# The last, short token tile of each batch spread over all 128 partitions, and smaller, reordered weight loads

### Which function is being tuned?

```python
# attention: batch 8, heads 8, 576 tokens, head size 64; 72 pooled keys
k_p = k.reshape(B, H, Sp, 8, D).mean(axis=3)
v_p = v.reshape(B, H, Sp, 8, D).mean(axis=3)
scores = scale * np.matmul(q, k_p.transpose(0, 1, 3, 2))
attn = softmax(scores)                          # over the 72 keys
x = np.matmul(attn, v_p)                        # then 4608 tokens x 512
# soft experts: 32 slots, 1024 hidden
logits = x @ phi
d = softmax over tokens(logits); slot_input = d.T @ x
slot_out[e] = np.maximum(slot_input[e] @ w1[e], 0.0) @ w2[e]
x = softmax over slots(logits) @ slot_out
# last layer
h = x @ w_in                                    # 4608 x 1024
solu = h * softmax(h)
ln = (solu - mean) / sqrt(var + 1e-06) * g_ln
out = ln @ w_out                                # 4608 x 512
```

### Which lines change?

The left tile's 64 tokens now fill 128 partitions: tokens on partitions 0 to 63 hold heads 0 to 3, and the same tokens on partitions 64 to 127 hold heads 4 to 7. The queries of the left tile are loaded in two transfers, transposed in two pieces, and the score products of two pairs run on the two halves of the array's columns. Maximum, exponential, sum and scaling of that tile work on 128 partitions and half the columns. Its logits are made from six transposed blocks rather than five, and its token weights (`dexp`) are kept in two zero-padded copies. In the weight loads, half 9 (second layer of expert 4) comes in four pieces, each behind the sums that free its place, half 12 is issued ahead of half 11, and eight transposes ahead of the last expert's second product are dropped.

```diff
--- before.py
+++ after.py
...
@@ -63,6 +63,13 @@
 BLOCKS = [min(P, PAIRS * PAIR - P * k) for k in range((PAIRS * PAIR + P - 1) // P)]
 NB = len(BLOCKS)
+
+
+LPAIRS = PAIRS // 2
+LOFF = LPAIRS * PAIR % P
+LSKIP = LPAIRS * PAIR // P
+LNB = NB - LSKIP
+LEND = LOFF + LNB * P
 GROUP = [0, 2, 3, 1]
 TINY = 1e-9
...
@@ -251,7 +260,7 @@
         def weights(e, layer):
             n = 2 * e + layer
-            return half(n % 10), sem(f"w_in{n % 10}"), {8: 32, 9: 32, 10: 16 * (1 + MC)}.get(n, 16 * (n // 10 + 1))
+            return half(n % 10), sem(f"w_in{n % 10}"), {8: 32, 9: 16 * 4, 10: 16 * (1 + MC)}.get(n, 16 * (n // 10 + 1))
         def ahead(b, par, t):
@@ -282,12 +291,24 @@
             for t in range(1, TILES):
                 step(B - 1, 1, t, False, True)
-        def head_sums(n, par, t):
-
-            return attn[0:n, par, t, :].rearrange("p (j w) -> p j w", w=PAIR)[:, :, 1:].rearrange("p j (h c) -> p j h c", c=HEAD)
-
-        def head_cols(n, par, t):
-            return head_sums(n, par, t)[:, :, :, 0:SP]
+        def tile_pairs(t):
+            return LPAIRS if t == TILES - 1 else PAIRS
+
+        def pair_rows(par, t):
+
+
+            first = LOFF if t == TILES - 1 else 0
+            return attn[:, par, t, first:first + tile_pairs(t) * PAIR].rearrange("p (j w) -> p j w", w=PAIR)
+
+        def head_sums(par, t):
+
+            return pair_rows(par, t)[:, :, 1:].rearrange("p j (h c) -> p j h c", c=HEAD)
+
+        def head_cols(par, t):
+            return head_sums(par, t)[:, :, :, 0:SP]
+
+        def per_head(stat, t):
+            return stat[:, 0:2 * tile_pairs(t)].rearrange("p (j h) -> p j h", h=2)
         def h_banks(par):
             return banks[:, 6 * par:6 * par + 2, :]
@@ -389,10 +410,11 @@
             def load_q(b, par, tiles=range(TILES)):
                 for t in tiles:
                     if t < 4:
-                        o, i = qb[par][:, t, :], q_main[:, t]
-                    else:
-                        o, i = ql[par][0:ROWS[4], :], q_left
-                    sp.dma_start(o.rearrange("p (h d) -> p h d", h=H), row(i, b)).then_inc(sem(f"q_in{par}{t}"), 16)
+                        sp.dma_start(qb[par][:, t, :].rearrange("p (h d) -> p h d", h=H), row(q_main[:, t], b)).then_inc(sem(f"q_in{par}{t}"), 16)
+                        continue
+                    for hh in range(2):
+                        sp.dma_start(ql[par][LEFT * hh:LEFT * (hh + 1), 0:DM // 2].rearrange("p (h d) -> p h d", d=D),
+                                     row(q_left[:, :, H // 2 * hh:H // 2 * (hh + 1), :], b)).then_inc(sem(f"q_in{par}{t}"), 16)
             def load_w(e, layer):
                 w, loaded, _ = weights(e, layer)
@@ -456,15 +478,16 @@
             load_part(9, 0, 2)
             sp.wait_ge(sem("lt_ps"), B * TILES)
             load_part(8, 2, 4)
-            sp.wait_ge(sem("dat_ps"), dat_count(B - 1, TILES - 1))
-            load_part(9, 2, 8)
+            for t, a, e in ((1, 2, 4), (3, 4, 7), (4, 7, 8)):
+                sp.wait_ge(sem("dat_ps"), dat_count(B - 1, t))
+                load_part(9, a, e)
             for c in range(MC):
                 if c < MC - 1:
                     sp.wait_ge(sem("hid0_chunk"), c + 1)
                 else:
                     sp.wait_ge(sem("hid_ps"), 1)
                 load_part(10, c, c + 1)
-            for n in range(11, 2 * E):
+            for n in (12, 11, *range(13, 2 * E)):
                 sp.wait_ge(sem("so_ps" if n % 2 else "hid_ps"), (n - 10) // 2 + 1)
                 load_w(n // 2, n % 2)
             sp.wait_ge(sem("hid_ps"), 5)
@@ -506,12 +529,10 @@
             pool.wait_ge(sem("pool_set"), 1)
             pool.affine_select(out=ident[:, :], in_=ident[:, :], compare_op=ALU.not_equal, fill=1.0, base=0,
                                pattern=[[-1, P]], channel_multiplier=1).then_inc(sem("ident_ready"), 1)
-            pool.memset(vpad[:, :, :], 0.0)
-            pool.memset(wphi[:, :], 0.0)
+            pool.memset(vpad[:, :, :], 0.0).then_inc(sem("zeros"), 1)
+            pool.memset(wphi[:, :], 0.0).then_inc(sem("zeros"), 1)
             pool.memset(kblk[1][:, :, :], 0.0).then_inc(sem("pool_set"), 1)
             pool.wait_ge(sem("pool_set"), 2)
-            for i in range(2):
-                pool.memset(ql[i][64:P, :], 0.0).then_inc(sem("zeros"), 1)
             pool.wait_ge(sem("zeros"), 2)
             def k_fold(b, level):
...
@@ -634,9 +655,9 @@
                 return act.activation(o, i, ACT.Copy, scale=scale)
             def qT_evac(tile):
-                n = ROWS[tile[2]]
+                m = tile_pairs(tile[2])
                 act.wait_ge(sem("qT_ps"), num(tile) + 1)
-                copy(qT[bit(tile)][:, :, 0:n], b_qT[:, :].rearrange("p (j n) -> p j n", j=PAIRS)[:, :, 0:n]).then_inc(sem("qT_sb"), 1)
+                copy(qT[bit(tile)][:, 0:m, :], b_qT[:, 0:m * P].rearrange("p (j n) -> p j n", j=m)).then_inc(sem("qT_sb"), 1)
             def one_half(name, b, out, scale, hh):
@@ -672,22 +693,26 @@
                 last.then_inc(sem("wphi_sb"), 1)
             def exps(tile):
-                a = head_cols(ROWS[tile[2]], tile[1], tile[2])
+                a = head_cols(tile[1], tile[2])
                 act.wait_ge(sem("s_sub"), num(tile) + 1)
                 act.activation(a, a, ACT.Exp).then_inc(sem("s_exp"), 1)
             def lt_evac(tile):
-                n = ROWS[tile[2]]
                 act.wait_ge(sem("lt_ps"), num(tile) + 1)
-                copy(lt[bit(tile)][:, 0:n], b_lt[:, 0:n]).then_inc(sem("lt_sb"), 1)
+                o, i = lt[bit(tile)][:, :], b_lt[:, 0:P]
+                if tile[2] == TILES - 1:
+                    o, i = o.rearrange("p (a n) -> p a n", a=2), b_lt[:, 0:LEFT][:, None, :].to_broadcast([P, 2, LEFT])
+                copy(o, i).then_inc(sem("lt_sb"), 1)
             def aT_evac(tile, hf):
-                n = ROWS[tile[2]]
                 act.wait_ge(sem("aT_ps"), num(tile) * 2 + (hf + 1))
-                if hf == 0:
-                    o, i = aT[bit(tile)][:, 0:4, 0:n], b_aT[0][:, :].rearrange("p (k n) -> p k n", k=4)[:, :, 0:n]
+                if tile[2] == TILES - 1:
+                    n = slice(LEFT * hf, LEFT * (hf + 1))
+                    o, i = aT[bit(tile)][:, 0:LNB, n], b_aT[hf][:, :].rearrange("p (k n) -> p k n", n=P)[:, 0:LNB, 0:LEFT]
+                elif hf == 0:
+                    o, i = aT[bit(tile)][:, 0:4, :], b_aT[0][:, :].rearrange("p (k n) -> p k n", k=4)
                 else:
-                    o, i = aT[bit(tile)][0:BLOCKS[4], 4, 0:n], b_aT[1][0:BLOCKS[4], 0:n]
+                    o, i = aT[bit(tile)][0:BLOCKS[4], 4, :], b_aT[1][0:BLOCKS[4], 0:P]
                 copy(o, i).then_inc(sem("aT_sb"), 1)
             def v72_evac(b, par):
@@ -701,7 +726,11 @@
             def d_exp(b):
                 act.wait_ge(sem("dlog"), b + 1)
-                act.activation(dexp[:, :, :], dlog[:, :, :], ACT.Exp).then_inc(sem("d_ready"), 1)
+                act.activation(dexp[:, 0:4, :], dlog[:, 0:4, :], ACT.Exp)
+                for hh in range(2):
+                    r = slice(LEFT * hh, LEFT * (hh + 1))
+                    last = act.activation(dexp[r, 4 + hh, :], dlog[r, 4, :], ACT.Exp)
+                last.then_inc(sem("d_ready"), 1)
             def dat_evac(b):
                 act.wait_ge(sem("dat_ps"), dat_count(b, TILES - 1))
@@ -916,11 +945,15 @@
         def _(dve):
             dve.memset(kraw[:, ODD, :], 0.0).then_inc(sem("raw_zero"), 1)
             dve.memset(kblk[0][:, :, :], 0.0)
-            dve.memset(c_all[64:P, :, 4, :], NEG)
-            pair_cols = attn[:, :, :, :].rearrange("p a t (j w) -> p (a t j) w", w=PAIR)
-            dve.memset(pair_cols[:, :, 0], 1.0)
             for hh in range(2):
-                dve.memset(pair_cols[:, :, 1 + hh * HEAD + SP], TINY)
+                dve.memset(dexp[LEFT * (1 - hh):LEFT * (2 - hh), 4 + hh, :], 0.0)
+            for pad in (slice(0, LOFF), slice(LOFF + LPAIRS * PAIR, LEND)):
+                dve.memset(attn[:, :, 4, pad], 0.0)
+            for pair_cols in (attn[:, :, 0:4, :].rearrange("p a t (j w) -> p a (t j) w", w=PAIR),
+                              attn[:, :, 4, LOFF:LOFF + LPAIRS * PAIR].rearrange("p a (j w) -> p a j w", w=PAIR)):
+                dve.memset(pair_cols[:, :, :, 0], 1.0)
+                for hh in range(2):
+                    dve.memset(pair_cols[:, :, :, 1 + hh * HEAD + SP], TINY)
             dve.memset(acc_slot[:, :], 0.0)
             dve.memset(acc_den[:, :], 0.0)
             dve.memset(slot_max[1][:, :], NEG)
...
@@ -1285,28 +1316,36 @@
             def qT_t(tile, early=False):
                 b, par, t = tile
-                n, g = ROWS[t], num(tile)
+                g = num(tile)
                 pe.wait_ge(sem("ident_ready"), 1)
-                pe.wait_ge(sem(f"q_in{par}{t}"), (b - par) * 8 + 16)
+                if t == 4:
+                    pe.wait_ge(sem(f"q_in{par}{t}"), (b - par) * 16 + 32)
+                else:
```

(98 more changed lines are left out.)

### What does the profiler show before the change?

How to read it: one execution, slowest core, us unless ns; L and a number is a source line. 1 busy time by engine, 2 the same in 40 slices (tenths; PEclk the granted TensorE clock), 3 DMA queues, 4 the chain that set the end, 5 groups by cost and what they waited for, 6 DMA issues and landing times.

```text
span 455.7 us, 10020 instructions
## 1 busy us (share of the span) xinstructions
PE 437.3 (96%) x3477; PEld 339.5 (75%) x3477; DVE 324.2 (71%) x551; ACT 264.5 (58%) x586; POOL 257.5 (57%) x349
## 2 busy tenths in 40 slices
PE   7799999999999989999889999999999999999997
PEld 6576777878787875444568788888888888888876
DVE  5788797888879784745488997777777777777311
ACT  2688778677777753215277756565665556666310
POOL 3769977788878230112014436666666676666540
PEclk9999999999999999999999999999999999999999
DMA  8979798998999958999700076666666666666732
GB/s 255 299 188 269 203 329 236 347 267 296 298 248 363 345 173 301 356 384 396 275 1 23 25 145 140 136 135 140 139 138 135 135 117 142 129 130 134 158 76 46
DMA packets 125743, 91.71 MB, mean 201 GB/s; under 512 B 104968, under 2 KB 105232, under 8 KB 123792
## 3 DMA queue, kind: packets, MB, share of 16 engines
q1 hardware_dynamic: 120544, 82.08, 66.0%
q10 hardware_dynamic: 5168, 9.24, 5.9%
HBM read 66.13 MB, written 9.44 MB: 166 GB/s over the span
## 4 chain that ended last, share of the span: by engine, by line
PE 81%; DMA 6%; DVE 5%; SPq 3%; ACT 2%; issue 2%; POOL 1%; DVEq 0%
PE banks L1693 13%; PE banks L1695 13%; PE banks L1694 13%; PE banks L1308 8%; DMA wslot<-in_moe_w 5%; PE banks L1365 5%; PE banks L1296 4%; PE banks L1381 3%; PE banks L1665 3%; PE banks L1414 3%; PE banks L1555 2%; PE banks L1389 2%; PE banks L1577 2%; PE banks L1316 1%; DMA ql<-in_q 1%
## 5 line engine op out<-in xcount | busy, mean ns | idle before, releaser
L1693 PE MATMUL banks<-wo_hi,uh 128*128 128x512 f32 x280 | 109.6, 391 | 0.2
L1695 PE MATMUL banks<-wo_hi,ul 128*128 128x512 f32 x280 | 109.0, 389 | 0.0
L1694 PE MATMUL banks<-wo_lo,uh 128*128 128x512 f32 x280 | 109.0, 389 | 0.0
L605 POOL TENSOR_TENSOR ul<-u_col,uh 128x1024 fp32r<-128x1024 f32 x30 | 72.2, 2406 | 15.7 <-ACT uh L634 14.5
L528 POOL TENSOR_TENSOR attn<-attn,srec 128x576 f32<-128x576 f32 (+1 forms) x40 | 45.9, 1149 | 36.6 <-DVE srec L968 36.5
L873 ACT ACTIVATE sq<-u,st 128x1024 f32<-128x1024 f32 x36 | 41.5, 1153 | 39.9 <-DVE u L1190 39.9
L1693 PEld LDWEIGHTS banks<-wo_hi,uh 128*128 128x128 f32 x280 | 52.6, 188 | 11.9 <-issue 0.7
L1695 PEld LDWEIGHTS banks<-wo_hi,ul 128*128 128x128 f32 x280 | 52.6, 188 | 11.0
L1694 PEld LDWEIGHTS banks<-wo_lo,uh 128*128 128x128 f32 x280 | 52.6, 188 | 10.7
L1190 DVE SCALAR_TENSOR_TENSOR u<-banks,ex 128x1024 f32<-128x1024 f32 x35 | 42.7, 1223 | 21.1 <-ACT ex L864 20.9
L1180 DVE TENSOR_REDUCE st<-banks 128x1 f32<-128x1024 f32 x35 | 42.7, 1220 | 18.6 <-PE banks L1665 18.6
(11 more groups left out here) (192 smaller groups left out, 783.9 us busy)
## 6 DMA issues: line engine op xcount, KB each, us to landing
wslot<-in_moe_w SPq DMA_DIRECT2D x13, 2048.0 KB, 11.2
u_col<-u_blk SPq DMA_DIRECT2D x240, 64.0 KB, 2.2
qb<-in_q SPq DMA_DIRECT2D x32, 256.0 KB, 6.7
out<-osb ACTq DMA_DIRECT2D x32, 256.0 KB, 2.6
vraw<-in_v SPq DMA_DIRECT2D x8, 640.0 KB, 5.7
kraw<-in_k SPq DMA_DIRECT2D x7, 640.0 KB, 9.7
vraw<-in_v SPq DMA_DIRECT2D x8, 512.0 KB, 4.0
kraw<-in_k SPq DMA_DIRECT2D x7, 512.0 KB, 8.6
```

The lines of the kernel that those rows point to most:

```text
L605: pool.tensor_tensor(ul[par][:, :, :].rearrange("p c (q t) -> p (c q) t", q=4), v, uh[par][:, :, :].bitcast(F32).rearrange("p c (q t) -> p ...
L1693: pe.matmul(ps[4 + par], uh[par][:, c, :], wo_hi[:, c, :], start=(c == 0), stop=False)
L1694: pe.matmul(ps[4 + par], uh[par][:, c, :], wo_lo[:, c, :], start=False, stop=False)
L1695: last = pe.matmul(ps[4 + par], ul[par][:, c, :], wo_hi[:, c, :], start=False, stop=(c == FC - 1))
```

### What were the times without the change?

| | |
|---|---|
| median of 3 runs | 456.94 us (455.74 to 457.05) |
| the profiled execution | 457.49 us, span 455.7 us |
| TensorE matmuls busy | 437.3 us (96%) |
| VectorE, ScalarE, GpSimd busy | 324.2, 264.5, 257.5 us |
| chain that ended last | PE 81%, DMA 6%, DVE 5% |
| granted TensorE clock | full in every slice |
| DMA read from memory | 66.13 MB |

### What happened to the run time?

Change in run time: -0.94%.

| | before | after |
|---|---|---|
| median of 6 runs | 457.08 us (455.74 to 459.14) | 452.71 us (452.44 to 454.41) |
| ratio, 95% interval | | 0.9906 (0.9880 to 0.9933) |
| the profiled execution, its span | 457.49 us, 455.7 us | 452.57 us, 450.8 us |
| TensorE matmuls, VectorE, ScalarE, GpSimd busy | 437.3, 324.2, 264.5, 257.5 us | 430.4, 316.0, 267.3, 252.6 us |
| chain that ended last, TensorE's share | 81% | 69% |

The change made the kernel 0.94% faster, about 4.3 us. Three lines of the page after: the span, TensorE's row, and the chain that ended last by engine.

A forecast was written before the change was run, and what follows sets the result against it. The prediction took TensorE to bound the kernel up to about 180 us and weight transfers after it. Savings of 5.0 us from the left tile and 0.8 us from the loads led to 451.2 us, range 449.0 to 454.5.

The forecast's parts named there:

- The first stage is bound by TensorE: Up to about 180 us: TensorE is busy 19.98 of 20 us, VectorE 16.68, GpSimd 15.96; savings there move the end forward.
- Scores side by side save 0.6 us a batch, query transposes 0.3, and six for five costs 0.2; together 0.7: Left tile on TensorE: paired scores take half, four query transposes become two, five attention transposes and logit products become six each.
- 5.6 us over eight batches, less 0.6, is 5.0: First stage: 0.7 us a batch over eight, less 0.6 for the first batch's other waits and the three-instruction exponential.
- the other engines are not what is waited for: First stage, left tile: VectorE, ScalarE and GpSimd do half the work there, but this was given no gain.
- Finer and reordered loads are worth 0.8 us: Expert weights: expert 4's second layer released up to 1 us earlier, expert 6's first layer moved ahead; gain 0.8 us.
- The experts are bound by the weight transfers: From about 180 us: DMA share 1.00, last product starts at 222.14 when its weights land; an earlier first stage moves everything.
- Dropping eight transposes removes no wait: Ahead of the last expert's product: leaving out eight transposes was said to remove no wait.
- The strongest rival: DMA, at 0.98 in the first stage, delivers late and the clock falls at the last product: about 460 us; slower: 0.03.

### Why was the prediction right?

The forecast was 451.2 us with a range of 449.0 to 454.5, faster; measured were 452.71 us, 4.3 us less than before (ratio 0.9906, 0.9880 to 0.9933). The main cause is the left tile's shorter work on TensorE, which was busy 19.98 of every 20 us in the first stage: an undisturbed batch fell from 20.16 to 19.44 us, and the left tile's part of the change alone ran 452.56 us (ratio 0.9911), all of the gain. The gain forecast was 5.7 us and 1.4 of it didn't come. The direction and the mechanism of the main part were right; the number fell inside the range with one term too large and one that gave nothing.

- *The first stage is bound by TensorE, so its savings count there.* Right. Four batches of six came down by 0.64 to 0.73 us each, and the experts' first product starts at 179.17 us rather than 182.84.
- *Scores side by side save 0.6 us a batch, query transposes 0.3, and six for five costs 0.2; together 0.7.* Right in the sum, by somewhat other terms. Read from a group's start to the next one's, the scores save 0.48 us (1.12 to 0.64) and not 0.6, the query transposes 0.31 (0.59 to 0.28), and six for five costs nothing that can be seen (0.54 us for the transposes of the attention both times). That is 0.79 us, and a batch got 0.72 shorter. That running beside each other is what shortens the scores was shown by naming the same 64 columns for all four products in the kernel before: they stay at 1.19 us, and the kernel at a ratio of 0.9991.
- *5.6 us over eight batches, less 0.6, is 5.0; the other engines are not what is waited for.* This is the step that was off in size. The experts started 3.7 us sooner in the profile after than in the one before. Most of the difference lies in two batches of 20.10 and 19.84 us, 1.06 us over the others' 19.44. In them VectorE starts the next turn of its loop 0.48 and 0.21 us late, which now passes through ScalarE to TensorE. With VectorE's loop written out, and nothing else changed, all six batches take 19.38 to 19.40 us, the experts start at 177.62 and the kernel runs 451.56 us, 0.95 less than the changed kernel with eight more transposes (452.51) on the same chip. Two smaller terms vary from execution to execution: the profile after starts its first left tile 0.44 us later than the one before, and has a wait of 0.46 us for the output weights that the one before lacks. That wait is 0.34 and 0.63 us in two other profiles with the old left tile and absent in several with the new one, so it can't be put down to the change. The prediction looked only at how busy VectorE was (16.68 of 20 us), not at how much lateness the chain from VectorE over ScalarE to TensorE could take once TensorE was 3.6% faster.
- *Finer and reordered loads are worth 0.8 us.* Not seen. By themselves in the kernel before they gave 456.90 us, a ratio of 1.0006 (0.9983 to 1.0029), so 0.8 us lies at the very edge of what can't be excluded. The profiles speak against it: from the experts' first to last product it took 37.53 us with the new loads alone, and 37.53 and 37.64 in two kernels with the old ones. The 39.30 of the profile before stands alone.
- *The experts are bound by the weight transfers.* Only by a little. With one 2 MB transfer left out the stage still takes 36.50 us, against 37.56 after the change. That the end followed the first stage is right all the same, since TensorE's own work there moved forward too.
- *Dropping eight transposes removes no wait.* Right: with them put back the kernel runs 452.51 us and the clock of the profile is 1.000 either way.
- *The strongest rival, a DMA too full to keep up and a falling clock, about 460 us.* The clock stayed at 1.000 and the end came sooner. But the DMA did come closer to its limit. In nine of eleven profiles with the new left tile GpSimd waits for keys at about 70 us, and in none of the three with the old one. Up to 1.0 us of this costs nothing (the batch takes 20.10 or 20.11 us with it or without); 1.2 and 1.3 us go with 20.33 and 20.18; and in two profiles 2.7 us of it made the batch 21.5 us long. TensorE itself waited once for queries in the first stage, 0.9 us for the first left tile at 19.9 us, as before (0.8 us).

The two late turns (1.06 us) and the loads (0.8 us forecast, none seen) cover the missing 1.4 us and 0.5 more; the interval of the measured ratio is 2.4 us wide, and how the gain splits can't be told closer. Start-up alone moves single profiles by up to 0.8 us: the first left tile's transposes start between 19.05 and 19.88 us in executions of these kernels.

### What carries over to other kernels?

When the bound engine is made faster by a few per cent, look at which waits of the other engines ended just ahead of it, for they had been hidden for free; here the start of a loop's turn on VectorE cost about a fifth of what the change gave (0.95 of 4.3 us), and removing the wait that the trace named (a maximum held up by GpSimd) moved nothing, since the lateness came from further up. A DMA share of 1.00 beside a TensorE that is also full says that both are near the limit: take one transfer away before counting on either (here the experts went from 37.56 to 36.50 us and no further). And compare the same interval in several executions before explaining it; 1.7 us between two single profiles (39.30 and 37.56 us for the experts) was no effect of the change. The same holds for an edit that goes with another one: the stretch ahead of the experts was 0.46 us shorter with one exponential and the column sums moved, and just as short with the one exponential alone.

### What did the runs show of the hardware?

- Products addressed to the two 64-column halves of the array overlap even when the order is half 0, half 0, half 1, half 1: four take 0.72 us, against 0.71 in turn and 1.19 all on one half. Their passes begin in pairs about 0.01 us apart in both orders, and one by one 0.12 us apart on one half. The Trainium skill, "TensorEngine Tiling (Array Packing)", section Key Properties, says that different tiles can load weights and multiply in parallel; the runs agree, and add that neighbours in the order need not alternate.
- VectorE's maximum of two 128x1 operands in SBUF took 0.91 to 1.16 us before the change (0.51 to 1.08 after) while GpSimd worked on values in SBUF, and ended with it (83.60 + 1.06 against 83.10 + 1.54); the last two times, with no addition on GpSimd beside it, it took 0.16 us, and with one operand in PSUM 0.16 us each of eight times. The Trainium skill, "SBUF — State Buffer", section "SBUF: two separate sides", has an exclusive lock between a VectorE operation with two SBUF inputs and a GpSimd operation that reads SBUF, where the later one fully blocks; the traces agree.
- With the column sums moved away TensorE was busy 0.45 of the 2 us from 174, its longest wait 1.11 us. The granted clock then read 0.50, the lower level of 1.2 GHz, and 40 small products took 2.68 us rather than 1.43. It read 1.00 before 174 and again from 180.
- VectorE started the second and third turn of its loop 0.48 and 0.21 us after it could have in the changed kernel. There was no such gap in the kernel before, and the gaps went when the loop was written out. What it waits for isn't shown by the profile, and wasn't found.
